# Attention and two gated layers on one core: the opening in head pairs, unread products in its gaps, first-tile multiplications behind the next maxima

## The diff under test

The 16 jobs of the opening are ordered by head pair instead of by batch, so that one group of 8 jobs fills two of the four row blocks of the first tile; its values, its split into high and low part and the wait of the first layer's products go by these halves. PE gets 40 products of the identity with itself, whose result nothing reads: 6 ahead of the scores, 24 behind them, 5 and 5 later. The values of the first group go ahead of the transposes of the second. The masks are put in place by ACT instead of four DMAs, and the queries and keys of a job come in one contiguous row for each partition and half. In the first tile the multiplications by the inverse sum move from 4 places behind their unit to 6 and 7, the places of units and transposes move with them, and each multiplication also accumulates its row sum, which nothing reads.

```diff
+WARM = (6, 24, 5, 5)
-START_AT = (-8, 19, 49, 75, 106)
+START_AT = (-7, 19, 49, 75, 106)
-UNIT_AT = ((0, 5, 11, 15), (0, 7, 13, 19))
-BATCH_AT = ((12, 13, 16, 21, 27, 29), (9, 13, 18, 20, 27, 30))
-PV_AT = (33, 32)
+UNIT_AT = ((-1, 5, 11, 16), (0, 7, 13, 19))
+BATCH_AT = ((14, 17, 20, 23, 28, 29), (9, 13, 18, 20, 27, 30))
+PV_AT = (35, 32)
-MULTIPLY_AFTER = ((4, 4), (5, 7))
-TAKE_AFTER = (1, 1)
-SPLIT_AFTER = ((1, 2), (2, 3))
+MULTIPLY_AFTER = ((6, 7), (5, 7))
+TAKE_AFTER = (-1, 1)
+SPLIT_AFTER = ((1, 1), (2, 3))
...
+        p_sum = sb(first, "p_sum", [P, ROWS * FIRST])
...
                 for half in range(2):
-                    sp.dma_start(raw(n)[0][D * half:D * half + D, :, :],
-                                 qT[n, :, :].rearrange("(h d) c -> d h c", h=2)).then_inc(s_q[n % 2], 16)
+                    sp.dma_start(raw(n)[0][D * half:D * half + D, :, :].rearrange("d h c -> d (h c)"),
+                                 qT[n, :, :]).then_inc(s_q[n % 2], 16)
...
             load_raw(0)
+            load_queries(0)
             sp.dma_start(v0_sb[:, :, :], v0.rearrange("p (s c) -> p s c", c=P)).then_inc(s_ev, 16)
-            load_queries(0)
             load_keys(0)
             load_raw(1)
-            place_masks()
...
-                    if i == 0 and j == PIECES - 1:
+                    if i == 0 and j == PIECES // 2:
 
-                        pool.wait_ge(s_enm, 1)
+                        pool.wait_ge(s_enm, 2)
...
+            def warm(n):
+
+                for _ in range(n):
+                    nc.tensor.matmul(ps_y[:, 1024:1024 + P], ident[:, :], ident[:, :], start=True, stop=True, skip_group_check=True)
...
                 if c == 0:
-                    pe.wait_ge(s_exl, 1 + k % 2)
+                    pe.wait_ge(s_exl, 2 * (k // 2 + 1))
...
-            early_scores(0)
-            early_scores(1)
             pe.wait_ge(s_ident, 2)
+            warm(WARM[0])
+            for g in range(GROUPS):
+                early_scores(g)
+            warm(WARM[1])
             early_transposes(0)
+            warm(WARM[2])
+            early_values(0)
             early_transposes(1)
-            early_values(0)
+            warm(WARM[3])
             early_values(1)
...
+            def place_masks():
+                act.wait_ge(s_mask, 8)
+                for h in range(2):
+                    nc.scalar.activation(q_mask[D:P, h, :], mask_q[D:P, :], ACT.Copy).then_inc(s_maskd, 1)
+                    nc.scalar.activation(k_mask[D:P, h, :], mask_k[D:P, :], ACT.Copy).then_inc(s_maskd, 1)
...
+            place_masks()
             early_exp(0)
             early_exp(1)
-            queries_end(0)
             queries_high(0, 0)
             early_take(0)
             queries_high(0, 1)
+            early_split(0, 0)
+            early_split(0, 1)
+            early_take(1)
             keys_high(0, 0)
-            early_take(1)
+            queries_end(0)
             keys_high(0, 1)
-            early_split(0)
-            early_split(1)
+            early_split(1, 0)
+            early_split(1, 1)
...
+                if n < FIRST:
+
+                    nc.vector.tensor_scalar(probs(r), probs(r), rden[:, r:r + 1], None, ALU.mult, ALU.add,
+                                            accum_out=p_sum[:, ROWS * n + r:ROWS * n + r + 1]).then_inc(s_nm, 1)
+                    return
                 nc.vector.tensor_scalar(probs(r), probs(r), rden[:, r:r + 1], None, ALU.mult).then_inc(s_nm, 1)
```

More of the change, by code:

```diff
@@ L40 @@
 E0 = JOBS * BLK
-EG = E0 // 2
+GROUPS = 2
+EG = E0 // GROUPS
+EJ = JOBS // GROUPS
+WARM = (6, 24, 5, 5)
 ROWS = 8
@@ L123 @@
 INVERT_AFTER = (3, 3)
-MULTIPLY_AFTER = ((4, 4), (5, 7))
-TAKE_AFTER = (1, 1)
-SPLIT_AFTER = ((1, 2), (2, 3))
+MULTIPLY_AFTER = ((6, 7), (5, 7))
+TAKE_AFTER = (-1, 1)
+SPLIT_AFTER = ((1, 1), (2, 3))
 LOAD_AT = ((-40, -17), (-42, -24))
-PREP_AT = ((-12, -11, -7, -5, -7, -3, 0, -5, -5), (-12, -12, -9, -6, -6, -5, -4, -7, -9))
+PREP_AT = ((-12, -11, -7, -4, -7, -1, 0, -4, -4), (-12, -12, -9, -6, -6, -5, -4, -7, -9))
 def late(n):
@@ L259, in build @@
         pt_sb = sb(first, "pt_sb", [P, 2, NJ, SQ])
-        used = P + 4 * ROWS + 2 * (SQ + S) + 4 * BLK + 4 * (SQ - 2 * BLK + S) + 2 * NJ * P + PCOLS + 2 * NJ * SQ
+        used = P + (4 + FIRST) * ROWS + 2 * (SQ + S) + 4 * BLK + 4 * (SQ - 2 * BLK + S) + 2 * NJ * P + PCOLS + 2 * NJ * SQ
         sb(first, "rest", [P, ATT_SLOTS * SLOT_BYTES // 4 - used])
@@ L485, in e_cols, with e_halves @@
             return part[:, EG * g:EG * (g + 1)]
+        def e_halves(part, m):
+            return part[:, E0 // 2 * m:E0 // 2 * (m + 1)]
         def e_rows(part, g):
@@ L490, in e_stat, with e_score, e_out, e_by_batch @@
         def e_stat(part, g):
[L491 to L500, removed]
+            return part[:, EJ * g:EJ * (g + 1)]
+        def e_score(g):
+            return ps_y[:, 512 * g:512 * g + EG]
+        def e_out(m, e):
+            if m == 0:
+                return bank(2)[:, 0:EG // 2] if e == 0 else ps_h[:, 0:EG // 2]
+            return ps_y[:, 512 * e:512 * e + EG // 2]
+        def e_by_batch(m, e):
+            return e_out(m, e).rearrange("p (k b c) -> p k b c", k=NK // 2, c=BLK)
+        def e_tile(part, m, e):
+            x = part[:, NK // 2 * m:NK // 2 * (m + 1), 0:B * BLK].rearrange("p k (b c) -> p k b c", c=BLK)
+            return x[:, :, e::2, :]
         def stored(engine, i):
@@ L533, in load_keys @@
                 for half in range(2):
-                    sp.dma_start(raw(n)[1][D * half:D * half + D, :, :],
-                                 kT[n, :, :].rearrange("(h d) c -> d h c", h=2)).then_inc(s_k[n % 2], 16)
+                    sp.dma_start(raw(n)[1][D * half:D * half + D, :, :].rearrange("d h c -> d (h c)"),
+                                 kT[n, :, :]).then_inc(s_k[n % 2], 16)
             def copy_keys(n):
@@ L539, in copy_keys @@
                 sp.dma_start(k_mask[0:D, :, :].bitcast(F32), k_both[0:D, :, :].bitcast(F32)).then_inc(s_kc, 16)
[L541 to L545, removed]
             def load_v(n):
@@ L622, in _ @@
             for g in range(2):
-                sp.dma_start(e_cols(q0_raw, g), e_cols(q0T, g)).then_inc(s_eq[g], 16)
+                sp.dma_start(e_halves(q0_raw, g), e_halves(q0T, g)).then_inc(s_eq[g], 16)
             load_raw(0)
+            load_queries(0)
             sp.dma_start(v0_sb[:, :, :], v0.rearrange("p (s c) -> p s c", c=P)).then_inc(s_ev, 16)
-            load_queries(0)
             load_keys(0)
             load_raw(1)
-            place_masks()
             load_v(0)
@@ L830, in early_scores @@
                 pe.wait_ge(s_ek[g], 16)
-                for i in range(JOBS // 2):
+                for i in range(EJ):
                     a = EG * g + BLK * i
@@ L834, in early_scores @@
                         d = slice(D * h, D * h + D)
-                        last = nc.tensor.matmul(ps_y[d, 512 * g + BLK * i:512 * g + BLK * i + BLK],
+                        last = nc.tensor.matmul(e_score(g)[d, BLK * i:BLK * i + BLK],
                                                 q0_raw[d, a:a + BLK], k0_raw[d, a:a + BLK],
@@ L841, in early_transposes @@
                 pe.wait_ge(s_enm, g + 1)
-                for i in range(JOBS // 4):
-                    last = nc.tensor.transpose(ps_y[:, 512 * (2 + g) + P * i:512 * (2 + g) + P * i + P],
+                for i in range(EJ // 2):
+                    last = nc.tensor.transpose(bank(g)[:, P * i:P * i + P],
                                                p0[:, EG * g + P * i:EG * g + P * i + P], ident[:, :])
@@ L850, in early_values @@
                 pe.wait_ge(s_etk, g + 1)
-                for s in range(JOBS // 4 * g, JOBS // 4 * (g + 1)):
+                for j in range(EJ // 2):
+                    s = EJ // 2 * g + j
+                    col = BLK * j
                     for e in range(2):
@@ L855, in early_values @@
                             keys = slice(BLK * e, BLK * e + BLK)
-                            last = nc.tensor.matmul(e_out(e)[d, BLK * s:BLK * s + BLK], v0_sb[keys, s, d], pt0[keys, s, d],
+                            last = nc.tensor.matmul(e_out(g, e)[d, col:col + BLK], v0_sb[keys, s, d], pt0[keys, s, d],
                                                     start=True, stop=True, skip_group_check=True)
@@ L889, in unit @@
                     if n == 0:
-                        pe.wait_ge(s_maskd, 64)
+                        pe.wait_ge(s_maskd, 4)
                 for h in range(2):
@@ L906, in transposes @@
                 elif b == 0:
-                    pe.wait_ge(s_exl, 2)
+                    pe.wait_ge(s_exl, 4)
                 else:
@@ L1093, in early_take, with early_split @@
                 act.wait_ge(s_etr, g + 1)
[L1094 to L1098, removed]
+                nc.scalar.activation(pt0[:, EJ // 2 * g:EJ // 2 * (g + 1), :],
+                                     bank(g)[:, 0:EG].rearrange("p (s c) -> p s c", c=P), ACT.Copy).then_inc(s_etk, 1)
+            def early_split(m, e):
```

(38 more changed lines are left out.)

## The computation

```python
def _attn_ref(q, k, v):                      # (4, 8, 576, 64) each
    block = 64
    scores = (1.0 / np.sqrt(D)) * np.matmul(q, k.transpose(0, 1, 3, 2))
    pos = np.arange(S)
    mask = pos[:, None] // block >= pos[None, :] // block
    scores = np.where(mask, scores, -1000000000.0)
    scores = scores - np.max(scores, axis=-1, keepdims=True)
    attn = np.exp(scores)
    attn = attn / (np.sum(attn, axis=-1, keepdims=True) + 1e-09)
    return np.matmul(attn, v)

def _moe_ref(x, w_in, w_out):                # (2304, 512), (512, 2048), (2048, 512)
    h = x @ w_in
    g = h * (1.0 / (1.0 + np.exp(-h)))
    return g @ w_out

# reference: attention, heads side by side to (2304, 512), _moe_ref,
# then the same layer with exp(-1.702 * h) and its own weights
```

## Baseline

| | |
|---|---|
| time, median of 3 runs | 949.68 us |
| the profiled execution's own time | 947.78 us |
| its span | 946.0 us |
| PE busy | 928.8 us (98%) |
| DVE busy | 528.2 us (56%) |
| ACT busy | 384.5 us (41%) |
| POOL busy | 299.6 us (32%) |
| granted clock of PE | 1.00 in every stretch |
| DMA | 179.57 MB, mean 190 GB/s |

### Its profile

How to read it: one execution, slowest core, us unless ns; L and a number is a source line. 1 busy time by engine, 2 the same in 40 slices (tenths; PEclk the granted TensorE clock), 3 DMA queues, 4 the chain that set the end, 5 groups by cost and what they waited for, 6 DMA issues and landing times.

```text
span 946.0 us, 14419 instructions
## 1 busy us (share of the span) xinstructions
PE 928.8 (98%) x5304; PEld 795.0 (84%) x5304; DVE 528.2 (56%) x1096; ACT 384.5 (41%) x854; POOL 299.6 (32%) x408
## 2 busy tenths in 40 slices
PE   5999999999999999999999999999999999999998
PEld 4888877787778777877788889999999999999997
DVE  6777756565657556655445435454654455644443
ACT  4677634453435434543323323232433233523222
POOL 6899337653554354435717200000000000000000
PEclk9999999999999999999999999999999999999999
DMA  9555695795788764888537986434364534364431
GB/s 267 168 149 159 184 315 175 232 326 179 220 268 263 245 195 137 267 268 272 181 116 279 360 314 210 125 111 131 104 191 110 134 102 132 107 195 104 131 102 67
DMA packets 65190, 179.57 MB, mean 190 GB/s; under 512 B 7136, under 2 KB 8800, under 8 KB 59232
## 3 DMA queue, kind: packets, MB, share of 16 engines
q1 hardware_dynamic: 64688, 177.99, 59.8%
q10 hardware_dynamic: 432, 0.66, 0.2%
HBM read 130.02 MB, written 44.56 MB: 185 GB/s over the span
## 4 chain that ended last, share of the span: by engine, by line
PE 94%; DVE 1%; POOL 1%; ACT 1%; issue 0%; POOLq 0%
PE ps_y L967 20%; PE ps_y L1025 13%; PE ps_a L1026 7%; PE ps_h L950 7%; PE ps_h L952 6%; PE ps_h L951 6%; PE ps_a L929 5%; PE ps_a L917 4%; PE ps_a L998 4%; PE ps_a L1001 4%; PE ps_a L1000 4%; PE ps_h L998 3%; PE ps_h L1001 3%; PE ps_h L1000 3%; PE ps_a L869 2%; PE ps_a L897 2%
## 5 line engine op out<-in xcount | busy, mean ns | idle before, releaser
L967 PE MATMUL ps_y<-g_hi,w_hl 128*128 128x512 f32 (+1 forms) x640 | 189.1, 378 | 0.0
L1025 PE MATMUL ps_y<-o_hi,w_out 128*128 128x512 f32 x368 | 139.9, 391 | 0.0
L967 PEld LDWEIGHTS ps_y<-g_hi,w_hl 128*128 128x128 f32 x640 | 112.0, 189 | 16.6 <-DVE g_lo L1376 0.4
L967 PE MATMUL ps_y<-g_lo,w_hl 128*128 128x512 f32 (+1 forms) x320 | 118.5, 370 | 0.0
L1152 ACT ACTIVATE g_f<-ps_h 128x512 f32<-128x512 f32 (+1 forms) x71 | 40.8, 575 | 189.2 <-PE ps_h L952 189.2
L950 PE MATMUL ps_h<-x_hi,w_hl 128*128 128x512 f32 (+1 forms) x284 | 111.6, 393 | 0.2 <-POOL w_hl L750 0.2
L1371 DVE SCALAR_TENSOR_TENSOR g_f<-g_f,ps_h 128x512 f32<-128x512 f32 x63 | 43.3, 688 | 117.8 <-ACT g_f L1152 117.4
L952 PE MATMUL ps_h<-x_lo,w_hl 128*128 128x512 f32 (+1 forms) x284 | 107.7, 379 | 0.0
L951 PE MATMUL ps_h<-x_hi,w_hl 128*128 128x512 f32 (+1 forms) x284 | 107.2, 377 | 0.0
L1026 PE MATMUL ps_a<-o_hi,w_out 128*128 128x256 f32 x368 | 103.0, 280 | 0.0
L1133 ACT ACTIVATE p_sb<-ps_a,nmax 128x512 f32<-128x512 f32 (+4 forms) x128 | 72.3, 572 | 67.0 <-DVE nmax L1340 66.5
(11 more groups left out here) (151 smaller groups left out, 1899.3 us busy)
## 6 DMA issues: line engine op xcount, KB each, us to landing
w_form<-f_split SPq DMA_DIRECT2D x168, 256.0 KB, 2.7
w_hl<-w_split SPq DMA_DIRECT2D x30, 1024.0 KB, 7.5
w_raw<-w_chunks SPq DMA_DIRECT2D x42, 512.0 KB, 5.7
w_split<-w_hl SPq DMA_DIRECT2D x16, 1024.0 KB, 7.8
f_split<-stage SPq DMA_DIRECT2D x24, 512.0 KB, 5.7
o_split<-stage SPq DMA_DIRECT2D x16, 512.0 KB, 4.1
w_out<-o_split SPq DMA_DIRECT2D x16, 512.0 KB, 7.5
k_raw<-kT SPq DMA_DIRECT2D x28, 288.0 KB, 5.9
```

The costliest lines, as they stand in the source:

```text
L967: last = nc.tensor.matmul(bank_y(t, k), lhs, rhs, start=(part == 0 and f == 0 and (t > 0 or k % 2 == 0)), stop=(part == 2 and f == NF - 1) ...
L1025: nc.tensor.matmul(y_main(k), lhs, rhs[:, h, 0:512], start=begin, stop=end, skip_group_check=True)
```

## A guess before measuring

PE, busy 928.8 of 946.0 us, was taken as the bound. Opening at zero, 1.5 us off for first-tile waits and some 0.5 us for quicker products made about 2 us off: 947.6 us, between 944.8 and 950.8.

## Timing with the edit

About level: a run takes 0.27% less time than it did.

The changed kernel takes 945.96 us, the median of 20 runs (945.03 to 947.89), against 948.78 us of the kernel before in 20 runs of the same comparison (947.39 to 953.98). The ratio is 0.9973, with a 95% interval from 0.9965 to 0.9980: about 2.6 us less. The profiled execution of the changed kernel took 946.66 us, with a span of 944.9 us, 1.1 us under the span of before; it is one of the slower executions of the changed kernel, and the one of before one of the faster, so the two profiles show 1.1 us of the 2.8 us between the medians. The record of the granted clock over the whole span is 1.00 in 14 of the 20 runs of the changed kernel (median 945.75 us) and 0.998 in six (median 946.76 us); the profiled execution is one of the six.

The account below looks back on a forecast made before the run.

Parts of the forecast that it names:

- The price is an accumulation on 32 multiplications.: First tile: accumulating on 32 multiplications was entered as a cost, without a size, for which DVE has room.
- The opening at zero, give or take 1 us.: Opening: quicker transposes against 48 matmul records and a longer ACT chain, put at zero, give or take 1 us.
- The longer chain on ACT: Opening: ACT has takes, splits and query ends in a longer chain before the first exponential; no separate size.
- The unread products buy 0.5 us on each group of transposes, 2 x 24 records at 0.09 us against a gap of 3.6 us.: Opening: unread products quicken PE, about 0.5 us per transpose group; 48 records take some 4.3 us against a 3.6 us gap.
- Less than half the pace: Opening: after idling PE works at less than half pace, transposes taking 1.09 us, the next group 0.60 us.
- The 0.5 us that the sum took off for quicker products: PE: quicker products were to save some 0.5 us, bringing the sum to about 2 us off.
- The new places give 1.5 us of the 3.3 us of waits.: First tile: multiplications behind the next maxima win back about half of PE's 3.3 us exponential waits, minus 1.5 us.
- POOL's wait of 1.53 us for raw weights goes, and POOL moves up as far.: First tile: mask copies leave the queue, POOL's 1.53 us wait mostly goes, and POOL moves up about as far.
- The strongest way to the other side: Opening: 48 records at 0.27 us take 13 us, first transposes come 9 us late, time 955 us; no separate chance.

## Review

### Why the prediction was right, and where it was right for the wrong reason

The prediction was 947.6 us, in 944.8 to 950.8 us, with "faster by over 0.3%" at 0.40 and "within 0.3%" at 0.46. Measured were 945.96 us against 948.78 us, ratio 0.9973 (0.9965 to 0.9980): inside the range, and faster by about 2.6 us, or 0.27%, where the forecast took off 2.1 us from 949.68 us. That lies in the second class, near its bound. The bounds and the region were right: in the profiled executions of all eight kernels the time behind the second chunk of the second tile is the same within 0.5 us, and PE is the engine whose idle time is won. But the terms of the sum were not what made it, and that their total came close is luck: a gain of some 2.8 us stands where the sum had a price, the opening costs some 1.2 us where the sum had nothing, and the new places do little more than make that good.

The main cause of the gain is the accumulation that nothing reads. Added alone to the kernel before, with nothing else changed, it gives 946.27 us, ratio 0.9970 (0.9958 to 0.9981), all of the gain; with it alone taken out of the changed kernel, 0.9990 (0.9980 to 1.0001) is left. It changes how the multiplication runs beside a busy POOL: over the first tile a plain one on 256 columns took 796 ns on average, an accumulating one 473 ns, although the plain one is the quicker beside an idle POOL (0.48 us against 0.74 us on 512 columns). How the shorter multiplications reach the time is traced only in part: PE's idle time from 18 to 110 us fell from 4.2 to 3.4 us, and the profiled span by 1.5 us. The Trainium skill has the rule for it in SBUF — State Buffer, Who interferes with whom: the accumulating form stays off the port pair that VectorE shares with GpSimd.

Point by point:

- **"The price is an accumulation on 32 multiplications."** This is the step that failed. The accumulation was entered as a cost, and it is the gain. The trace of before had the sign of it: one pair of multiplications on 576 and 128 columns took 1.21 us (0.71 us for such a pair beside an idle POOL, at 103.4 us), and, by shape, 796 ns on 256 columns stood beside 706 ns on 512.
- **The opening at zero, give or take 1 us.** It costs. The new opening with its unread products, alone, gives ratio 1.0013 (1.0001 to 1.0026), 1.2 us slower, and its first exponential starts at 21.88 us in place of 19.93 us. The longer chain on ACT was named and its price was not worked out: without the unread products the first exponential still starts at 21.18 us, 1.25 us late. Part of the cost in the profiled execution is a slower clock (0.78 as the mean of 26 to 38 us).
- **The unread products buy 0.5 us on each group of transposes, 2 x 24 records at 0.09 us against a gap of 3.6 us.** The pace came: 0.60 us in place of 1.09 us. "Less than half the pace" was too much: 1.09 us set against 0.35 us compares four transposes from start to end with the time from their start to the next group's, and 1.09 against 0.60 us is 1.8 times; the 1.12 us at a recorded clock of 0.50, without the unread products, say that it was the lower level. The 48 records took 5.62 us (0.12 us each), not 4.3 us, and the transposes started 1.7 us after their input was ready. Without the 40 products the kernel takes 945.11 us, ratio 0.9957 (0.9944 to 0.9970): they cost rather than give, as far as two intervals that overlap a little can say. The profiled executions are 1.7 us apart at the second chunk of the second tile, 0.7 us of which is the distance of the changed kernel's from its median. In these executions a quicker PE gains nothing where PE waits for ACT and DVE at either pace, and the stretch at 1.2 GHz moves from there (12 to about 21.4 us) into dense work (24.6 to 28 us), where it costs an estimated 1.7 us by the granted clock. A record of the clock that leaves room for such a stretch (0.998 over the span) is there in six of the 20 runs of the changed kernel only, which are 1.0 us slower than the others by their medians; the 14 at 1.00 (945.75 us) are still no quicker than the kernel without the products. The 0.5 us that the sum took off for quicker products is seen in no run. Of PE's gate the Trainium skill says in TensorE: Matmul & The Clock Gate, What's actually happening, that the low clock is the default and activity releases it; the half pace of the kernel without the products, 0.50 after its idle time, agrees.
- **The new places give 1.5 us of the 3.3 us of waits.** The mechanism is there: with the old opening, new places and accumulation the waits for exponentials are 1.7 us. But the time is that of the accumulation alone (0.9969 against 0.9970). In the profiled execution PE then waits 2.1 us for POOL, but it is the slowest of six (948.06 us, the others 945.55 to 945.88 us), so what takes the 1.5 us in the others isn't shown. The places pay only behind the later opening, where they make good what it costs: 0.9973 against 1.0020. So of the changed kernel's parts, taking the places back costs more (4.5 us) than taking the accumulation out (1.6 us); both are needed there to hold the gain that the accumulation alone brings without the new opening.
- **POOL's wait of 1.53 us for raw weights goes, and POOL moves up as far.** The first half is right, 0.18 us is left. The second is not: POOL starts that chunk at 26.29 us in place of 26.67 us, 0.4 us sooner. It was 1.1 us late on the chunk ahead of it (21.59 us in place of 20.47 us), as it now waits 2.9 us for the opening's multiplications on DVE, against 1.1 us.
- **The strongest way to the other side, 955 us from 24 products at the slow pace, 13 us.** It did not come about: 5.62 us for the 48 records.

What stays open: why the accumulation brings nothing behind the new opening with the places of before (1.0020 with it, 1.0013 without it). The clock doesn't seem to explain it, as the few runs recorded at 1.00 are level too (medians 948.67 us of three, and 948.86 us of four). Of the 4.5 us between the changed kernel and the same with the places of before the profile explains about 3 us; the rest goes with a recorded clock under 1.00 in nine of its twelve runs (median 951.31 us). The masks by ACT, the contiguous loads and the order by head pair were not run one by one.

### What to carry to other kernels

Where an elementwise operation of DVE on SBUF takes longer on a narrow tile than on a wide one, look at what POOL does at that time before moving the operation: another form of the same operation that does not meet POOL can be worth more than its placement. It is no gain beside an idle POOL, where it was the slower one here (0.74 against 0.48 us). Products that only keep PE busy gained nothing here, where PE waits for other engines at either pace; that they help where PE itself is late was not tried. Before adding them, ask whether PE's stretch at its lower clock lies over idle or over dense work. A change of several parts that gains 0.3% can hold one part that gains it all and two that cancel: take it apart before the next is built on it.

### What the runs showed of the hardware that was not expected

- A form that does more work, `TENSOR_SCALAR_CACHE_REDUCE` with a `DVE_READ_ACCUMULATOR` of 0.08 us behind it, is quicker beside a busy POOL than the plain `TENSOR_SCALAR` (473 against 796 ns on 128x256) and slower beside an idle one (0.74 against 0.48 us on 128x512).
- The record of the granted clock can miss a stretch. The kernel before shows 1.00 from 12.2 to 18.6 us, and its four transposes take 1.09 us there. With the accumulation alone the same transposes take 1.09 us too, at 12.08 us, and the window says 0.53:

```profile
12.20:18.60 6.40, 5.71 (x84) 4.12 (x84) 5.39 (x10) 4.39 (x9) 3.63 (x5) 0.53 1.04 282
```

  The duration of a known instruction (1.09 us at one level, 0.60 us at the other) is the surer reading. So "granted clock 1.00 in every stretch" of the kernel before does not hold for its opening, and a run recorded at 1.00 may still have had a slower stretch.
- The fall of the clock came 1.2 us after PE was busy again, not during its idle time: idle until 23.40 us, 2.4 GHz until 24.6 us, then 1.2 GHz until 28 us with PE busy throughout. With plain multiplications it was the same at another place: idle for 1.74 us until 40.80 us, 2.4 GHz until 41.9 us, then 1.2 GHz. Such a gap isn't always followed by a fall: with the places of before, PE was idle for 1.67 us until 22.45 us and for 1.66 us until 26.34 us, and the products behind both kept the full pace (0.28 us each on 256 columns).
